# Attention, gating and two MLPs in one kernel: how the second head's row minimum is taken, where the products with v stand, and in what order the one-tile round is turned

**Trace summary.** How to read it: one execution, slowest core, us unless ns; L and a number is a source line. 1 busy time by engine, 2 the same in 40 slices (tenths; PEclk the granted TensorE clock), 3 DMA queues, 4 the chain that set the end, 5 groups by cost and what they waited for, 6 DMA issues and landing times. The chain is left out here.

```text
span 915.6 us, 16591 instructions
## 1 busy us (share of the span) xinstructions
PE 817.7 (89%) x5819; PEld 595.7 (65%) x5819; DVE 551.7 (60%) x1112; ACT 487.3 (53%) x729; POOL 248.7 (27%) x154
## 2 busy tenths in 40 slices
PE   4899899899899898898899898878578999999998
PEld 3666666666666666666666666544235888888886
DVE  3666666666766666667667666350007667766673
ACT  2555565555555555555655654321019666666662
POOL 2304304304214124124034030000008544443333
PEclk9999999999999999999999999989989999999999
DMA  5343203213113023023023061707990000000000
GB/s 129 140 126 78 61 20 78 48 30 77 30 48 77 15 63 77 1 76 77 0 77 78 1 236 67 276 2 291 395 401 15 24 24 23 23 23 23 23 22 24
DMA packets 82161, 75.50 MB, mean 82 GB/s; under 512 B 42448, under 2 KB 60880, under 8 KB 81616
## 3 DMA queue, kind: packets, MB, share of 16 engines
q1 hardware_dynamic: 79792, 74.47, 25.6%
q10 hardware_dynamic: 2336, 0.59, 0.3%
HBM read 70.32 MB, written 4.72 MB: 82 GB/s over the span
## 5 line engine op out<-in xcount | busy, mean ns | idle before, releaser
L478 ACT ACTIVATE prob<-ps,neg_max 128x1152 f32<-128x1152 f32 x144 | 175.8, 1221 | 213.4 <-DVE spare L395 213.4
L280 PE MATMUL ps<-ident,prob 128*128 128x128 f32 x1296 | 174.6, 281 | 51.4 <-ACT prob L478 49.9
L391 DVE TENSOR_REDUCE part_neg<-ps 128x1 f32<-128x512 f32 x288 | 191.8, 688 | 46.2 <-PE ps L254 37.3
L280 PEld LDWEIGHTS ps<-ident,prob 128*128 128x128 f32 x1296 | 140.8, 142 | 107.0 <-ACT prob L478 97.9
L296 PE MATMUL ps<-probT,v_nat 128*64 128x256 f32 (+1 forms) x1152 | 160.5, 414 | 0.0
L363 DVE COPY probT<-ps 128x128 f32<-128x128 f32 (+1 forms) x192 | 75.5, 421 | 101.9 <-PE ps L280 101.9
L451 ACT ACTIVATE probT<-ps 128x512 f32<-128x512 f32 x208 | 116.8, 593 | 33.8 <-PE ps L280 33.8
L208 POOL TENSOR_TENSOR kT<-k_raw,ones 128x1152 fp32r<-128x1152 f32 x15 | 31.6, 2107 | 342.4 <-DVE k_raw L432 342.4
L254 PE MATMUL ps<-kT,qT_hi 64*128 64x512 f32 (+1 forms) x768 | 111.7, 366 | 4.8 <-DVE qT_lo L380 2.6
L296 PEld LDWEIGHTS ps<-probT,v_nat 128*64 128x64 f32 x1152 | 74.5, 136 | 51.2 <-issue 10.9
L948 PE MATMUL ps<-w_hi,g_even 128*128 128x512 f32 x320 | 102.7, 392 | 2.2 <-POOL g_even L1032 2.0
(11 more groups left out here) (142 smaller groups left out, 1002.9 us busy)
## 6 DMA issues: line engine op xcount, KB each, us to landing
slot<-in_moe_w SPq DMA_DIRECT2D x16, 2048.0 KB, 12.8
v_nat<-in_v SPq DMA_DIRECT2D x16, 576.0 KB, 4.8
k_nat<-in_k SPq DMA_DIRECT2D x30, 288.0 KB, 4.0
q_nat<-in_q SPq DMA_DIRECT2D x32, 256.0 KB, 4.2
out<-res SPq DMA_DIRECT2D x18, 256.0 KB, 2.0
slot<-in_moe_w_in SPq DMA_DIRECT2D x2, 2048.0 KB, 20.7
slot<-in_moe_w_out SPq DMA_DIRECT2D x8, 512.0 KB, 16.8
q_nat_r<-in_q SPq DMA_DIRECT2D x32, 32.0 KB, 3.6
```

What stands on the lines that cost most here:

```text
L280: last = nc.tensor.transpose(dst[:, n * P:(n + 1) * P], prob[h][:, kt * P:(kt + 1) * P], ident[:])
L391: nc.vector.tensor_reduce(part[:, c:c + 1], ps[:, 3 * h + c, :], AX.X, ALU.min).then_inc(part_done, 1)
L478: nc.scalar.activation(prob[h][:], row, ACT.Exp, bias=neg_max[:, j:j + 1], scale=-1.0, accum_out=sums).then_inc(exp_done, 1)
```

**Old kernel.**

| | before |
|---|---|
| time, median of 3 runs | 920.11 us (918.93 to 920.70) |
| profiled execution | 917.36 us, span 915.6 us |
| TensorE busy (matmul) | 817.7 us, 89% of the span |
| VectorE busy | 551.7 us, 60% |
| ScalarE busy | 487.3 us, 53% |
| TensorE from 16 to 640 us | 558.25 us busy of 624, granted clock 0.99 |
| L391, reduce of 512 columns | 288 times, 688 ns each |
| L478, exponential of 1152 columns | 144 times, 1221 ns each, 213.4 us idle before them, behind L395 |
| L432, VectorE copy of 1152 columns from PSUM | 15 times, 1358 ns each |
| L363, VectorE copy of 128 columns from PSUM | 128 times, 286 ns each |

**Reference program.**

```python
def _attn_ref(q, k, v):                       # q, k, v: (4, 8, 1152, 64) float32
    B, H, S, D = q.shape
    factor = 2
    scale = 1.0 / np.sqrt(D)
    q_pool = q.reshape(B, H, S // factor, factor, D).mean(axis=3)
    scores = scale * np.matmul(q_pool, k.transpose(0, 1, 3, 2))
    scores = scores - np.max(scores, axis=-1, keepdims=True)
    attn = np.exp(scores)
    attn = attn / (np.sum(attn, axis=-1, keepdims=True) + 1e-09)
    return np.matmul(attn, v).astype(np.float32)

def reference(**kwargs):
    ...
    attn_out = _attn_ref(**attn_kwargs)
    B, H, S, D = attn_out.shape
    x = np.ascontiguousarray(attn_out.transpose(0, 2, 1, 3)).reshape(B * S, H * D)
    x = _moe_ref(x=x, **moe_kwargs)
    return _moe2_ref(x=x, **moe2_kwargs)
```

**Patch.** The second head's minimum, until now two reduces over 512 columns and one accumulating instruction over 128, becomes one accumulating instruction over the 1152 columns of its row in PSUM. It waits for all three chunks of scores and writes its full-size result to a new tile, `spare1`. The 18 products of a group are done in four visits, all ahead of the first head's turning (8 in round 3, 10 in round 4, 10 in round 0 of the next pair, 8 in round 1), and none between the two turnings. In MIX the turned chunks lie in banks 2, 1 and 0, the short chunk is turned first and into bank 0, VectorE copies it out first, and the waits of the next round's scores follow the new banks. `spare1` finds its place because the q tiles are laid out at their true width, and one weight load behind attention waits for the last minimum, and no longer for the last scores.

```diff
--- before.py
+++ after.py
@@ -26,6 +26,7 @@
     CHUNK = [(0, 4), (4, 8), (8, 9)]
     NCH = len(CHUNK)
     assert CHUNK[-1][1] == KT and 2 * QR == P and 2 * D == P
+    LARGE = 3.4028234e38
     EXP_SCALE = -1.0 / (2.0 * float(D) ** 0.5)
 
 
@@ -51,8 +52,7 @@
 
     PV_ORDER = [(kt, h) for kt in range(KT) for h in range(2)]
 
-    PV_AT = {(3, 0): (0, 0, 0, 8), (3, 1): (0, 0, 8, 10), (4, 0): (0, 0, 10, 18),
-             (0, 0): (1, 1, 0, 10), (0, 1): (1, 1, 10, 12), (1, 0): (1, 1, 12, 18)}
+    PV_AT = {3: (0, 0, 0, 8), 4: (0, 0, 8, 18), 0: (1, 1, 0, 10), 1: (1, 1, 10, 18)}
     OUT_AT = {1: 0, 3: 1}
     PV_EVAC_AT = {0: 0, 2: 1}
 
@@ -76,8 +76,8 @@
         probT = [sb(f"probT{g}", [P, KT, 2, GN[g]]) for g in range(2)]
         ones, warm = sb("ones", [P, 1]), sb("warm", [P, 1])
         outT = [sb(f"outT{g}", [P, GN[g]]) for g in range(2)]
-        part_neg = sb("part_neg", [P, 2, 2])
-        spare = sb("spare", [P, P])
+        part_neg = sb("part_neg", [P, 2])
+        spare = [sb("spare0", [P, P]), sb("spare1", [P, S])]
         neg_max = sb("neg_max", [P, TILES])
         row_sum = [sb(f"row_sum{i}", [P, QT + 1, 2]) for i in range(2)]
         mix_sum = [sb(f"mix_sum{i}", [P, 1]) for i in range(2)]
@@ -169,7 +169,7 @@
                     sp.dma_start(row_sum[par][0:QR, QT, h:h + 1], mix_sum[par][QR * h:QR * h + QR, :]).then_inc(mix_in, 16)
 
             over_pairs(sp, body)
-            sp.wait_ge(scores_full, PAIRS * ROUNDS * NCH)
+            sp.wait_ge(neg_done, PAIRS * TILES)
             prefetch(sp, 2)
             sp.wait_ge(pv_done, PAIRS * 2 - 1)
             prefetch(sp, 3)
@@ -220,10 +220,15 @@
 
             over_pairs(pool, body)
 
-        def turned(h, c):
+        def turned(r, h, c):
 
             n = (CHUNK[c][1] - CHUNK[c][0]) * P
-            return ps[:, (c, (TBANK, 5, 4)[c])[h], 0:n]
+            place = (2, 1, 0) if r == MIX else ((0, 1, 2), (TBANK, 5, 4))[h]
+            return ps[:, place[c], 0:n]
+
+        def turned_as(r, c):
+
+            return (1, 2, 0)[c] if r == MIX else c
 
         @block.tensor
         def _(pe):
@@ -259,14 +264,19 @@
 
                 before = tiles_of(p, r)
                 if c == 0:
-                    wait(pe, first_evac, before - (0 if r == MIX + 1 else 1))
-                    if r == MIX + 1 and not last:
-                        pe.wait_ge(k_copied, p + 1)
+                    if r == MIX + 1:
+                        wait(pe, third_evac, before)
+                        if not last:
+                            pe.wait_ge(k_copied, p + 1)
+                    else:
+                        wait(pe, first_evac, before - 1)
                 elif c == 1:
                     wait(pe, second_a, p * ROUNDS + r)
                     wait(pe, third_evac, before)
-                elif r == MIX + 1 and not last:
-                    pe.wait_ge(q_evac, p + 1)
+                elif r == MIX + 1:
+                    wait(pe, first_evac, before)
+                    if not last:
+                        pe.wait_ge(q_evac, p + 1)
                 elif r != MIX:
                     wait(pe, second_b, doubles_of(p, r))
 
@@ -274,8 +284,8 @@
 
                 tau = tiles_of(p, r) + h
                 pe.wait_ge(exp_done, tau + 1)
-                for c in range(NCH):
-                    dst = turned(h, c)
+                for c in (2, 0, 1) if r == MIX else range(NCH):
+                    dst = turned(r, h, c)
                     for n, kt in enumerate(range(*CHUNK[c])):
                         last = nc.tensor.transpose(dst[:, n * P:(n + 1) * P], prob[h][:, kt * P:(kt + 1) * P], ident[:])
                     last.then_inc(ptr_full, 1)
@@ -330,9 +340,8 @@
                         turn_k_and_q(p + 1, q_row)
                     if r in OUT_AT and not first:
                         turn_out(p - 1, OUT_AT[r])
-                    visit(p, par, r, 0, first)
+                    visit(p, par, r, first)
                     turn_prob(p, r, 0)
-                    visit(p, par, r, 1, first)
                     if r != MIX:
                         if r in OUT_AT and not first:
                             pe.wait_ge(out_evac, (p - 1) * 2 + OUT_AT[r] + 1)
@@ -344,9 +353,9 @@
                     pe.wait_ge(out_evac, p * 2 + 1)
                     turn_out(p, 1)
 
-            def visit(p, par, r, n, first):
-                if (r, n) in PV_AT:
-                    g, back, lo, hi = PV_AT[r, n]
+            def visit(p, par, r, first):
+                if r in PV_AT:
+                    g, back, lo, hi = PV_AT[r]
                     if not (back and first):
                         pv(p - back, par ^ back, g, lo, hi)
 
@@ -356,7 +365,7 @@
             g = group_of(r)
             k0, k1 = CHUNK[c]
             n = k1 - k0
-            src = turned(h, c)
+            src = turned(r, h, c)
             if r == MIX:
                 return copy(probT[g][:, k0:k1, :, 2 * P:2 * P + QR], src.rearrange("p (c h q) -> p c h q", c=n, h=2))
             col = ROUND[r] % 2 * P
@@ -379,20 +388,26 @@
             dve.wait_ge(first_qh, 1)
             nc.vector.scalar_tensor_tensor(qT_lo[0][:], first_q_row, EXP_SCALE, qT_hi[0][:].bitcast(F32), ALU.mult, ALU.subtract).then_inc(first_ql, 1)
 
-            def maximum(p, r, h):
-
-                tau = tiles_of(p, r) + h
-                j = tiles_of(0, r) + h
+            def minimum_by_chunks(p, r):
+
+                tau, j = tiles_of(p, r), tiles_of(0, r)
                 full = (p * ROUNDS + r) * NCH
-                part = part_neg[:, h]
-                wait(dve, neg_done, tau - 1)
+                wait(dve, neg_done, tau)
                 for c in range(2):
                     dve.wait_ge(scores_full, full + c + 1)
-                    nc.vector.tensor_reduce(part[:, c:c + 1], ps[:, 3 * h + c, :], AX.X, ALU.min).then_inc(part_done, 1)
+                    nc.vector.tensor_reduce(part_neg[:, c:c + 1], ps[:, c, :], AX.X, ALU.min).then_inc(part_done, 1)
                 dve.wait_ge(scores_full, full + NCH)
-                dve.wait_ge(part_done, tau * 2 + 2)
+                dve.wait_ge(part_done, (p * ROUNDS + r) * 2 + 2)
                 wait(dve, exp_done, tau - TILES + 1)
-                nc.vector.tensor_scalar(spare[:], ps[:, 3 * h + 2, 0:P], part[:, 0:1], part[:, 1:2],
+                nc.vector.tensor_scalar(spare[0][:], ps[:, 2, 0:P], part_neg[:, 0:1], part_neg[:, 1:2],
+                                        ALU.min, ALU.min, accum_out=neg_max[:, j:j + 1]).then_inc(neg_done, 1)
+
+            def minimum_of_row(p, r):
+
+                tau, j = tiles_of(p, r) + 1, tiles_of(0, r) + 1
+                dve.wait_ge(scores_full, (p * ROUNDS + r) * NCH + NCH)
+                wait(dve, exp_done, tau - TILES + 1)
+                nc.vector.tensor_scalar(spare[1][:], flat[:, 3 * BANK:3 * BANK + S], LARGE, LARGE,
                                         ALU.min, ALU.min, accum_out=neg_max[:, j:j + 1]).then_inc(neg_done, 1)
 
             def invert(p, par):
@@ -420,8 +435,9 @@
             def body(p, par, first, last):
                 for r in range(ROUNDS):
                     tau = tiles_of(p, r)
-                    for h in range(heads_of(r)):
-                        maximum(p, r, h)
+                    minimum_by_chunks(p, r)
+                    if r != MIX:
+                        minimum_of_row(p, r)
                     if r == 0 and not first:
                         invert(p - 1, par ^ 1)
                     if r in OUT_AT and not first:
@@ -431,10 +447,9 @@
                         wait(dve, k_low, p)
                         nc.vector.tensor_copy(k_raw[:], k_row).then_inc(k_copied, 1)
                     group_free(dve, p, r)
-                    dve.wait_ge(ptr_full, tau * NCH + 2)
-                    evac(nc.vector.tensor_copy, r, 0, 1).then_inc(second_a, 1)
-                    dve.wait_ge(ptr_full, tau * NCH + 3)
-                    evac(nc.vector.tensor_copy, r, 0, 2).then_inc(third_evac, 1)
+                    for c in (2, 1) if r == MIX else (1, 2):
+                        dve.wait_ge(ptr_full, tau * NCH + turned_as(r, c) + 1)
+                        evac(nc.vector.tensor_copy, r, 0, c).then_inc(second_a if c == 1 else third_evac, 1)
                     if r != MIX:
                         dve.wait_ge(ptr_full, tau * NCH + NCH + 3)
                         evac(nc.vector.tensor_copy, r, 1, 2).then_inc(third_evac, 1)
@@ -490,7 +505,7 @@
                     for h in range(heads_of(r)):
                         exponential(p, par, r, h)
                     group_free(act, p, r)
-                    act.wait_ge(ptr_full, tau * NCH + 1)
+                    act.wait_ge(ptr_full, tau * NCH + turned_as(r, 0) + 1)
                     evac(copy, r, 0, 0).then_inc(first_evac, 1)
                     if r == MIX:
                         if not last:
...
```

(10 more changed lines are left out.)

**Forecast.** The prediction took a loop through TensorE, VectorE and ScalarE to bound attention. Its terms, 0.5 + 0.2 + 0.2 + 0.25, gave some 1.15 us a pair, times 16 pairs 18 us, hence 902 us, range 891 to 914.

**Outcome.** Run time went down by 3.6%.

The changed kernel takes 886.44 us (median of 4 runs, 885.63 to 887.36) against 919.93 us for the kernel before beside it: a ratio of 0.9637, with a 95% interval of 0.962 to 0.9654. That is 33.5 us less, where 18 were forecast.

The account below looks back on a forecast made before the run.

Parts of the forecast that it names:

- What paces a round: In attention no single engine bounds the kernel; a loop through TensorE, VectorE and ScalarE does, about 7.1 us a round.
- How much sooner the second exponential starts: In two-head rounds, one pass takes about 1.48 us instead of 1.7, so the second exponential starts about 0.2 us sooner.
- Rounds 0 and 1: These two attention rounds were each to gain 0.2 us.
- Round 4 gains nothing: In attention's round 4, two more products cost 0.6 us, using up TensorE's idle 0.45 us, so nothing is gained.
- Round 3: TensorE bounds this round; moving two products from between the turnings removes 0.76 us, winning about 0.5 before the exponential binds.
- MIX: In the one-tile round, turning the short chunk first frees a bank early for the next scores, 0.2 to 0.3 us.
- The slower way: The accumulating pass costs two cycles a column, 2.5 us, losing about 2.6 us per pair, near 960 us; slower: chance 0.12.

**Why the prediction had the direction right and the size too small.**

The forecast was 902 us, in a range of 891 to 914; the changed kernel took 886.44 us against 919.93. The main cause of the gain: the second head's row minimum is ready sooner, so that its exponential starts right behind the first head's, 0.43, 0.27, 0.48 and 0.48 us earlier after the round's start in rounds 3, 4, 0 and 1, and the products that stood between the two turnings are out of its way. Attention's four two-head rounds lost 0.27 to 0.70 us each, 1.94 us of the 2.15 saved in each cycle of five rounds. Neither part does it alone. The one pass over the row, alone, took the kernel to 906.58 us against 917.5 beside it; the four visits alone to 918.82, no difference; both together to 892.7. With the pass lengthened from 1.35 to 1.75 us and all else as changed, the time went back to 910.42.

The step that failed is the 0.2 us by which the second exponential was to start sooner. The sum of the forecast was 1.15 us a pair (0.5 for round 3, nothing for round 4, 0.2 each for rounds 0 and 1, 0.25 for MIX), and 2.15 were measured. All of the difference lies in the four two-head rounds.

- **What paces a round: right.** The prediction named a loop through three engines: scores, first and second minimum on VectorE, second exponential, second turning, next scores. A pass 0.40 us longer made each two-head round 0.39 or 0.40 us longer, as such a loop must.
- **How much sooner the second exponential starts: too small, and the largest miss.** The prediction gave the pass 1.48 us by carrying the 0.12 us that the accumulating form costs over a copy at 128 columns (409 against 286 ns) over to 1152 columns, and then said 0.2 us sooner in every round. The pass took 1.352 us, no longer than a copy of that size (1.358). And the three instructions before, put at 1.7 us by their lengths in one round 4, took 1.73 us there from the first's start to the last's end, but 1.83 in the other two-head rounds. From the start of the second head's minimum to its exponential, round 4 went from 1.85 to 1.48 us; that was the shortest such way of the kernel before, which took 1.96 us in rounds 0 and 1, now 1.48 in both. So 0.37 us were won on this way in the one round looked at, and 0.48 in rounds 0 and 1.
- **Rounds 0 and 1: the term was mis-sized.** It was 0.2 us each and measured 0.49 and 0.48, by the earlier exponential just told. In round 0 this also needed the products moved: with the pass alone it stayed at 7.33 us.
- **Round 4 gains nothing: wrong.** It gained 0.27 us, all of it by the earlier second exponential: in either kernel the next scores start 2.50 us after that exponential, and with the pass alone, its products where they had been, the round took the same 6.84 us. Moving two more products into it cost it nothing. They were charged at 0.6 us against 0.45 us of idle time. From the first product to the first turning the time went from 2.46 us (326.88 to 329.34 before) to 2.85 (307.95 to 310.80), 0.39 more and not 0.6, since TensorE had not turned at once before either. From the first turning to the next scores it went from 2.79 us (329.34 to 332.13) to 2.12 (310.80 to 312.92), 0.67 less and not 0.45: two turnings back to back start 1.04 us apart, where the shown 1.20 us had been read as the cost of one. Of the 0.37 us won on VectorE, 0.10 was lost ahead of it, as the first head's minimum ended 2.94 us after the round's start in place of 2.84; it did so with the pass alone too, and the cause is open.
- **Round 3: right in kind, 0.5 forecast, 0.70 measured.** Here the moved products bring the most, but only with the early exponential: with the visits alone the round lost 0.27 us, with the pass alone nothing, with both 0.74. Of the 0.70 us, 0.43 are the earlier exponential (4.87 to 4.44 us after the round's start), and 0.27 the way from it to the next scores (2.76 to 2.49). The forecast let the exponential bind after 0.5 us, which is about 0.27 with its own 0.2 added; it was ready sooner than that.
- **MIX: right.** 0.2 to 0.3 us was forecast, and the round went from 5.84 to 5.63. With the old order of MIX put back into the changed kernel the time was 892.70 us, 6.3 more. Of that the rounds account for 2.6; about all the rest is a stretch behind attention that took 4.0 us longer at a lower granted clock (0.78 against 0.90, the same 297 matmuls), whose cause is open.
- **The slower way did not come.** It had the pass cost two cycles a column, 2.5 us, and the time near 960. From 1152 to 1536 columns the pass grew from 1.352 to 1.752 us, 1.04 ns a column. That is the rate of VectorE's copies (1.05 ns), where the slower way would have doubled it.

**What to carry to other kernels.**

Where two engines hand two tiles to and fro, look at the gap between the first and the second tile's step. Shortening what releases the second, and clearing what stands between the consumer's two steps, were worth 11 and 0 us singly here and 25 us together. Read the released time in every kind of round, not in one, and take the cost of back-to-back instructions from the distance of their starts, not from their shown lengths. A small fixed excess of a short instruction is no rate: a wider use of the same instruction may not show it.

**What the runs showed of the hardware that was not expected.**

The accumulating pass over 1152 columns from PSUM cost 1352 ns and the plain copy of as many 1358, while at 128 columns the accumulating form took 409 ns and the copy 286. The short one takes two scalars from SBUF that the instruction ahead has just written, and the long one takes constants; whether that is the difference was not tried. Its bfloat16 form of 1536 columns took 1752 ns, so the narrower output made nothing faster: 384 more columns cost 400 ns, the same rate as float32 copies show.
